# Recurrent attention beside a two-layer MLP: the next batch's scores and state products inside a batch's burst

### What does this kernel compute?

```python
def _attn_ref(r, k, v, w, u):
    ...
    for t in range(S):
        kt, vt, rt = (k[:, :, t], v[:, :, t], r[:, :, t])
        cur = np.einsum('bhd,bhe->bhde', u[None] * kt, vt)
        y[:, :, t] = np.einsum('bhd,bhde->bhe', rt, state + cur)
        state = w[None, :, :, None] * state + np.einsum('bhd,bhe->bhde', kt, vt)

def _moe_ref(x, w_in, w_out):
    h = x @ w_in
    g = h * (1.0 / (1.0 + np.exp(-1.702 * h)))
    return g @ w_out

def _moe2_ref(x, w_in, w_out):
    h = x @ w_in
    sp = np.where(h > 20.0, h, np.log1p(np.exp(np.minimum(h, 20.0))))
    return (h * np.tanh(sp)) @ w_out
```

### Which lines change?

Batches 9 to 23 lose their own place for scores and state products: they are computed inside the burst of the batch before (8 to 22), between the two parts of `before`. On VectorE the low part of x comes first in such a burst, then the whole work for the next batch, with `step` ahead of the second `select_sub`. Scores of the second half of the heads move to other columns of `b_bank`, and the second state product moves from `b_bank` to `y_bank`. Four small mask copies of the start go from VectorE to ScalarE. Batch 8 keeps its own place at the start of tile 1.

```diff
+MERGED = 2 * B
-SCORES = [{0: 2, 4: 3, 9: 4, 12: 5, 16: 6, 19: 7}] + [{3 * b: (t + 1) * B + b for b in range(B)} for t in range(1, NT - 1)] + [{}] * (NT + 1)
+SCORES = [{0: 2, 4: 3, 9: 4, 12: 5, 16: 6, 19: 7}, {0: MERGED}] + [{}] * (2 * NT - 2)
...
-            return (a_bank, b_bank)[sub][0:PR_ROWS, HP * SUB:HP * (SUB + D)].rearrange("p (h e) -> p h e", h=HP)
+            return (a_bank, y_bank)[sub][0:PR_ROWS, HP * SUB:HP * (SUB + D)].rearrange("p (h e) -> p h e", h=HP)
+
+        def sub_scores(half):
+
+            return (a_bank[:, 0:HP * SUB], b_bank[:, HP * SUB:2 * HP * SUB])[half]
...
-                    dve.wait_ge(y_done, B)
                 dve.wait_ge(ds_done, n + 1)
+                dve.wait_ge(y_done, n)
...
-            def later_attention(n):
+            def later_first(n):
 
                 age(n)
                 select_sub(n, 0)
+                step(n)
+
+            def later_rest(n):
+
                 select_sub(n, 1)
-                step(n)
                 if n < (NT - 1) * B:
                     age_again(n)
                 diagonal(n)
...
                 if s in BURST[t]:
-                    x_lo_part(BURST[t][s])
+                    n = BURST[t][s]
+                    ahead = MERGED <= n < NT * B - 1
+                    x_lo_part(n)
+                    if ahead:
+                        later_first(n + 1)
+                        later_rest(n + 1)
...
+            def score_halves(n, opens):
+
+                e = buffers(n)
+                for hp in range(HP):
+                    for sub in range(2):
+                        for half, p0 in enumerate((0, ODD)):
+                            own = slice(sub * SUB, (sub + 1) * SUB)
+                            pe.matmul(sub_scores(half)[sub * SUB:(sub + 1) * SUB, hp * SUB:(hp + 1) * SUB], e.rk[p0:p0 + D, 1, hp, own],
+                                      e.rk[p0:p0 + D, 0, hp, own], start=opens or half == 0, stop=True, skip_group_check=True)
...
-                for turned in (1, 0):
-                    for hp in range(HP):
-                        for half, p0 in enumerate((0, ODD)):
-                            sub = half ^ turned
-                            of = half_way if sub else state_at(n)
-                            ins = pe.matmul(y_part(hp, half, sub), of[p0:p0 + D, hp, :], e.rk[p0:p0 + D, 0, hp, sub * SUB:(sub + 1) * SUB],
-                                            start=turned == 1 and hp < 2, stop=False, skip_group_check=True)
-                    if turned:
-                        ins.then_inc(turned_done, 1)
-                        pe.wait_ge(turned_done, n - B + 1)
-
-            def update_halves(n):
+                before_part(n, 1).then_inc(turned_done, 1)
+                if ahead:
+                    pe.wait_ge(r_dec, n - B + 2)
+                    update_halves(n + 1, False)
+                pe.wait_ge(turned_done, n - B + 1)
+                if ahead:
+                    score_halves(n + 1, False)
+                    pe.wait_ge(ds_done, n + 2)
+                before_part(n, 0)
```

More of the change, by code:

```diff
@@ L792, in first_state, with masks_of_halves @@
                 act.activation(state[:, n], own_update(n), ACT.Copy).then_inc(state_new, 1)
+            def masks_of_halves():
+                for p0 in (0, SUB):
+                    for to, of in ((mask_sub, mask), (ident_sub, ident)):
+                        act.activation(to[p0:p0 + SUB, :], of[p0:p0 + SUB, p0:p0 + SUB], ACT.Copy).then_inc(sub_masks, 1)
             def attention(t, s):
@@ L879, in tile @@
                         pad(EARLY + s // 5)
+                    if t == 0 and s == 5:
+                        act.wait_ge(pattern, 4)
+                        masks_of_halves()
                     if t == 0 and s == max(BURST[0]) + 1:
@@ L1067, in select_sub @@
                     dve.wait_ge(sub_masks, 4)
-                    dve.wait_ge(y_done, B)
                 dve.wait_ge(ds_done, n + 1)
-                dve.tensor_tensor(amat_sub[:, half], scores_of(n)[half][:, 0:HP * SUB].rearrange("p (h t) -> p h t", h=HP),
+                dve.wait_ge(y_done, n)
+                dve.tensor_tensor(amat_sub[:, half], sub_scores(half).rearrange("p (h t) -> p h t", h=HP),
                                   mask_sub.rearrange("p (o t) -> p o t", o=1).broadcast_to([P, HP, SUB]), ALU.mult).then_inc(sel_done, 1)
@@ L1162, in attention @@
                     else:
-                        later_attention(SCORES[t][s])
+                        later_first(SCORES[t][s])
+                        later_rest(SCORES[t][s])
                 if s in BURST[t]:
-                    x_lo_part(BURST[t][s])
+                    n = BURST[t][s]
[4 more added lines that the diff above has]
+                        later_rest(n + 1)
             def split_g(g):
@@ L1216, in tile @@
                         decay_k(3)
-                        masks_of_halves()
                     if t == 0 and s in (3, 7):
@@ L1312, in scores @@
                 if n >= B:
-                    for hp in range(HP):
-                        for sub in range(2):
-                            for half, p0 in enumerate((0, ODD)):
-                                own = slice(sub * SUB, (sub + 1) * SUB)
-                                pe.matmul(banks[half][sub * SUB:(sub + 1) * SUB, hp * SUB:(hp + 1) * SUB], e.rk[p0:p0 + D, 1, hp, own],
-                                          e.rk[p0:p0 + D, 0, hp, own], start=True, stop=True)
+                    score_halves(n, True)
                     return
@@ L1360, in before @@
             def before(n):
-                e = buffers(n)
+                ahead = MERGED <= n < NT * B - 1
                 if n < (NT - 1) * B:
@@ L1367, in before, with before_part, update_halves @@
                 pe.wait_ge(xlo_done, n)
-                for turned in (1, 0):
-                    for hp in range(HP):
-                        for half, p0 in enumerate((0, ODD)):
-                            sub = half ^ turned
-                            of = half_way if sub else state_at(n)
-                            ins = pe.matmul(y_part(hp, half, sub), of[p0:p0 + D, hp, :], e.rk[p0:p0 + D, 0, hp, sub * SUB:(sub + 1) * SUB],
-                                            start=turned == 1 and hp < 2, stop=False, skip_group_check=True)
-                    if turned:
-                        ins.then_inc(turned_done, 1)
-                        pe.wait_ge(turned_done, n - B + 1)
-            def update_halves(n):
+                before_part(n, 1).then_inc(turned_done, 1)
[7 more added lines that the diff above has]
+                before_part(n, 0)
+            def before_part(n, turned):
+                e = buffers(n)
+                for hp in range(HP):
+                    for half, p0 in enumerate((0, ODD)):
+                        sub = half ^ turned
+                        of = half_way if sub else state_at(n)
+                        ins = pe.matmul(y_part(hp, half, sub), of[p0:p0 + D, hp, :], e.rk[p0:p0 + D, 0, hp, sub * SUB:(sub + 1) * SUB],
+                                        start=turned == 1 and hp < 2, stop=False, skip_group_check=True)
+                return ins
+            def update_halves(n, opens):
                 e = buffers(n)
@@ L1388, in update_halves @@
                             ins = pe.matmul(sub_update(sub)[p0:p0 + D, hp, :], e.ks[s0:s0 + SUB, 2 * hp + half, :],
-                                            e.vs[s0:s0 + SUB, 2 * hp + half, :], start=True, stop=True)
+                                            e.vs[s0:s0 + SUB, 2 * hp + half, :], start=opens or sub == 0, stop=True, skip_group_check=True)
                 ins.then_inc(ds_done, 1)
@@ L1427, in attention @@
                     if SCORES[t][s] >= B:
-                        update_halves(SCORES[t][s])
+                        update_halves(SCORES[t][s], True)
                 if s in BURST[t]:
```

### Where does the old version spend its time?

One profiled execution on the slowest core, in us unless ns is written; L12 is line 12 of the kernel. 1 busy time (PEld: TensorE's weight loads), 2 busy tenths in 40 slices (PEclk: granted clock), 3 DMA queues, 4 the chain that ended last, 5 costly groups with the idle time before them and its releaser, 6 DMA issues.

```text
span 863.2 us, 15989 instructions
## 1 busy us (share of the span) xinstructions
PE 851.8 (99%) x6427; PEld 705.1 (82%) x6427; DVE 365.6 (42%) x567; ACT 368.7 (43%) x681; POOL 230.1 (27%) x218
## 2 busy tenths in 40 slices
PE   9999999999999999999999999999999999999998
PEld 8988787788788778778888888888888888888886
DVE  7854436515443552532353433333433333333333
ACT  4634232232223222322565744446644447544444
POOL 5868404222231332221374420003120003100000
PEclk9999999999999999999999999999999999999999
DMA  9554304222330422221233000000100000100001
GB/s 267 167 192 115 95 11 114 72 65 65 93 87 17 120 75 65 63 68 32 80 105 101 15 2 0 1 1 1 74 0 1 1 0 1 74 1 0 1 1 73
DMA packets 38298, 49.92 MB, mean 58 GB/s; under 512 B 5937, under 2 KB 30514, under 8 KB 38226
## 3 DMA queue, kind: packets, MB, share of 16 engines
q1 hardware_dynamic: 37696, 48.72, 19.4%
q10 hardware_dynamic: 530, 0.20, 0.1%
HBM read 36.11 MB, written 4.72 MB: 47 GB/s over the span
## 4 chain that ended last, share of the span: by engine, by line
PE 95%; DVE 2%; issue 1%; POOL 1%; ACT 0%; DVEq 0%; POOLq 0%; ACTq 0%
PE h L1458 23%; PE acc L1486 22%; PE h L1530 21%; PE acc L1633 11%; PE pair L1633 8%; PE a_bank L1633 4%; PE pair L1373 2%; PE a_bank L1317 1%; PE pair L1356 1%; DVE arena L1142 1%; PE a_bank L1388 1%; PE a_bank L1322 0%; DVE arena L1120 0%; PE acc L1295 0%; PE pair L1388 0%
## 5 line engine op out<-in xcount | busy, mean ns | idle before, releaser
L1458 PE MATMUL h<-xs,win_hi 128*128 128x512 f32 (+1 forms) x636 | 179.0, 379 | 3.3 <-DVE g_lo L1174 3.3
L1174 DVE TENSOR_TENSOR g_lo<-h,g_hi 128x512 fp32r<-128x512 f32 (+1 forms) x106 | 67.7, 639 | 214.8 <-ACT g_hi L809 214.6
L1458 PEld LDWEIGHTS h<-xs,win_hi 128*128 128x128 f32 x636 | 112.3, 189 | 24.8 <-issue 4.0
L1246 DVE TENSOR_TENSOR g_lo<-arena,g_hi 128x512 fp32r<-128x512 f32 (+1 forms) x97 | 67.0, 691 | 133.1 <-ACT g_hi L936 133.1
L805 ACT ACTIVATE h<-h 128x512 f32<-128x512 f32 (+1 forms) x106 | 57.5, 542 | 132.3 <-PE h L1458 129.1
L809 ACT ACTIVATE g_hi<-h 128x512 fp32r<-128x512 f32 (+1 forms) x106 | 59.1, 557 | 126.1 <-PE acc L1486 125.4
L1238 DVE TENSOR_TENSOR arena<-h,arena 128x512 f32<-128x512 f32 (+1 forms) x97 | 66.4, 686 | 102.7 <-ACT arena L949 85.9
L933 ACT ACTIVATE arena<-arena 128x512 f32<-128x512 f32 (+1 forms) x97 | 60.9, 628 | 93.6 <-DVE arena L1238 93.6
L602 POOL TENSOR_TENSOR arena<-arena 112x1024 f32<-112x1024 f32 x20 | 48.2, 2408 | 190.8 <-DMA arena<-in_rk 186.0
L949 ACT ACTIVATE arena<-h 128x512 f32<-128x512 f32 x96 | 56.6, 589 | 80.7 <-PE h L1530 80.3
L1486 PE MATMUL acc<-g_hi,wout_hi 128*128 128x512 f32 (+1 forms) x318 | 85.1, 370 | 0.0
(11 more groups left out here) (178 smaller groups left out, 1380.2 us busy)
## 6 DMA issues: line engine op xcount, KB each, us to landing
mid<-in_wts SPq DMA_DIRECT2D x24, 384.0 KB, 6.2
arena<-in_rk SPq DMA_DIRECT2D x46, 192.0 KB, 3.4
xs<-xt SPq DMA_DIRECT2D x117, 48.0 KB, 2.0
arena<-in_k SPq DMA_DIRECT2D x22, 192.0 KB, 3.6
arena<-in_r SPq DMA_DIRECT2D x22, 192.0 KB, 3.8
arena<-in_v SPq DMA_DIRECT2D x22, 192.0 KB, 3.7
arena<-in_wts SPq DMA_DIRECT2D x8, 384.0 KB, 3.3
out<-mid SPq DMA_DIRECT2D x4, 768.0 KB, 3.3
```

The lines of the kernel that those rows point to most:

```text
L1174: dve.tensor_tensor(g_lo[:, g % 2, cols], h_cols(g), f32(g_hi[:, g % 2, cols]), ALU.subtract).then_inc(glo_done, 1)
L1246: dve.tensor_tensor(g_lo[:, g % 2, cols], h_of(n)[:, cols], f32(g_hi[:, g % 2, cols]), ALU.subtract).then_inc(glo_done, 1)
L1458: ins = pe.matmul(hb, w[:, f, kd, :], x_part(lo, par, kd)[:, c0:c1], start=i + kd == 0, stop=i == 2 and kd == KD - 1)
```

### What were the times without the change?

| | |
|---|---|
| time, median of 3 runs | 863.61 us (862.48 to 864.11) |
| profiled execution: time, span | 865.2 us, 863.2 us |
| PE busy | 851.8 us, 99% |
| VectorE (DVE), ScalarE (ACT), GpSimd (POOL) busy | 365.6, 368.7, 230.1 us |
| mean granted TensorE clock | 0.997 |
| chain that ended last | PE 95%, DVE 2%, issue 1%, POOL 1% |
| PE idle before L1458, put down to `g_lo` of L1174 | 3.3 us |

### What happened to the run time?

Faster: a run takes 1.3% less time than it did.

| | before | after |
|---|---|---|
| median | 863.57 us (862.48 to 864.11, 4 runs) | 851.81 us (850.76 to 852.71, 4 runs) |
| ratio | | 0.9865 (0.9847 to 0.9883) |
| span of the profiled execution | 863.2 us | 849.2 us |
| span up to the low part of batch 7 | 96.46 us | 91.21 us |
| from there to the low part of batch 23 | 305.71 us | 296.96 us |

The kernel is 11.8 us faster, twice what was forecast. The profiled execution of the kernel before is its longest (865.2 us; all its other runs took 861.4 to 864.5 us), so its 14.0 us over after are too many, and the excess lies in the first stretch. A slip ahead of the prediction: the place called batch 12's there, at 268 us, is batch 16's.

What follows compares the result with a forecast made beforehand. TensorE was taken to bound the kernel; 3.0 us for 15 places plus 3.5 us for drains, less about 1 us for added shape changes and semaphores, gave 5.5 to 6 us off: 858.0 us, range 855.8 to 861.6.

Steps and rivals of the forecast that it cites:

- TensorE's own stream is what counts: Whole kernel where the change acts: TensorE is busy 99% of the span, so only time leaving its own stream counts.
- A place of its own for the scores costs 0.20 us over its products: TensorE, 15 places removed: late starts of 0.09 and 0.11 us at the changes between large and small matmuls, 3.0 us off.
- The wait of a burst for its own first part costs 0.235 us: TensorE, weight load waiting for the first part of `before` to drain: state products fill it in 15 bursts, 3.5 us off.
- A deduction of 1 us for new changes of shape within the burst: TensorE within the merged bursts: added changes between shapes and semaphores take about 1 us from the gain.
- The mask copies are small and off the path: Four mask copies: small and not on TensorE's path, with no time put down for them.
- VectorE's longer block just fits: VectorE after the low part of x: 3.14 us of next-batch work fits the 3.35 us idle before the next `g_lo`.
- The rival, a stall of 0.6 us a burst: VectorE's longer block meets GpSimd's decays, late `g_lo` stalls TensorE 0.6 us in 15 bursts: about 867 us; slower, chance 0.05.

### Why was the prediction wrong?

Forecast were 858.0 us, range 855.8 to 861.6, and faster. Faster it was, by 11.8 us and not 5.6: 851.81 us.

**The main cause.** TensorE's stream lost 15 changes from large to small matmuls and back, and 15 waits for its own drain. With the merged bursts alone, the mask copies left where they were, the kernel took 853.90 us, ratio 0.9897 (0.9879 to 0.9914): 9.1 of the 11.2 us that the whole change gave against the same base of 862.99 us (11.8 against 863.57). The period of a batch, from one low part of x to the next on VectorE, fell from 15.03 to 14.35 us. The smaller rest, 1 to 2 us, came from the four mask copies that VectorE no longer makes. The forecast failed by its sizes, two prices on TensorE of which both were read too low, and by one term put at nothing.

**That TensorE's own stream is what counts: right.** From the low part of batch 7 to that of batch 23, where the bursts merged, the span fell by 8.75 us and PE's busy time by 8.79 us, with the same 3201 matmul records, and TensorE waited for no `g_lo` there. From the last batch's low part to the end both kernels took 461.03 us.

**A place of its own for the scores costs 0.20 us over its products: mis-sized, 0.34 to 0.39 us.** I read the late start of the first small matmul (0.09 us) and of the first large one after them (0.11 us). With one large matmul put into the middle of each merged burst, the period rose by 0.39 us, and the kernel took 857.05 us; what merging gave less the price of the drain is 0.34 us. So 15 places were 5.1 to 5.9 us and not 3.0. What I missed is behind the starts: the next large matmul is late as well (two take 0.57 us for 0.45), and the first four small ones are slower than the rest (0.27 us each for 0.22). The Trainium skill, "TensorEngine Tiling (Array Packing)", section "Key Properties", says that a change of the tiling mode, not just of the tile, drains TensorE; the trace agrees as far as a loss at such a change goes, with 0.43 us from a large matmul among small ones to the next start, beside 0.23 us in the stream, and 0.04 us at most between small ones of 48 and 64 rows.

**The wait of a burst for its own first part costs 0.235 us: mis-sized, 0.34 us.** The mechanism was right: with the wait moved ahead of the state products, so that nothing fills it, the kernel took 855.98 us, 4.2 us more than after, and idle time of 3.5 us was back. But the period rose by 0.34 us, 5.1 us for 15 and not 3.5. The next product started 0.27 us later, not 0.235, and the products behind it ran later still; why is not shown.

**A deduction of 1 us for new changes of shape within the burst: not settled.** From state products to scores and back to `before` the starts follow within 0.04 us. The prices of a place and of a drain, each measured by a run of its own, add up to 0.73 us a batch, and merging gave 0.68, 10.2 us for 15. The 0.05 us between them, 0.75 us for 15, could be this deduction; the runs do not tell it from the spread of the two prices. What was lost besides is a single gap of 1.4 us after the burst of batch 9, put down to issue, which the sum did not have.

**The mask copies are small and off the path: wrong.** They took 5.28 us on VectorE and 0.82 us on ScalarE, and TensorE stood still 1.98 us for the `g_lo` behind them. The page of before had said it: L1142 on VectorE held about 1% of the chain that ended last, and waits of TensorE for `g_lo` were listed with 3.3 us, 1.98 us of them this one. Moved alone they gave a ratio of 0.9986 (0.9976 to 0.9996), 1.2 us; put back into the kernel after, they cost 2.1 us. So this term was 1 to 2 us and not nothing. The Trainium skill, "SBUF — State Buffer", section "Who interferes with whom", says that a VectorE instruction with two SBUF inputs contends with a GpSimd instruction that reads SBUF, while ScalarE has ports of its own. The trace agrees as far as it goes: GpSimd was busy 4.93 of 5 us beside the copies on VectorE, which took 1.01 to 2.33 us each, and ScalarE's took 0.24 to 0.26 us each with GpSimd busy too. No run took GpSimd away, so its part in the 5.28 us is not shown by itself.

**VectorE's longer block just fits: right, by luck in part.** Its work for the next batch took 3.02 us (286.91 to 289.93) and `g_lo` still waited for ScalarE. The 3.14 us of the forecast were read where GpSimd was idle, as it was in five of these sixteen batches of the kernel before; in the other eleven the first operation of the block alone took 1.33 to 3.31 us. With the low part behind that work instead of ahead of it, the kernel took 853.24 us; the intervals overlap, and the period inside a tile stayed at 14.34 us. The rival, a stall of 0.6 us a burst by the meeting with GpSimd, did not come: behind a burst GpSimd now started 3.2 to 4.2 us after the low part of x had, when the block, over after 3.63 us, was done or nearly so, and the age operation that had taken 2.80 us took 0.35 us. The forecast gave no reason why the two would miss each other.

### What carries over to other kernels?

Where TensorE is full, count how often its stream changes between large and small matmuls, and price a change by the period of the whole pattern, not by the first start on each side; a drain likewise costs more than its idle row. Put independent products behind a wait of the engine for itself. A line that holds even 1% of the chain that ended last is on the path, however small its operands. A stall's price is taken from several runs and not from the one that was profiled, and a block's length from all its instances and not from one: another engine's work may lie beside most of them.

### What did the runs show of the hardware that was not expected?

- The four mask copies of 64x64 took 5.28 us on VectorE beside a busy GpSimd, in two different kernels, and 0.82 us on ScalarE, 1.3 us and 0.2 us each.
- The same TensorE stall of 1.98 us was followed by a stretch of 5 us with a mean granted clock of 0.66 in one execution and of 1.00 in another.
- A place of small matmuls between large ones cost 0.34 to 0.39 us beyond its products, and TensorE's wait for its own matmuls 0.34 us where its idle row says 0.235.
- An operation of 112x192 on VectorE took 0.35 us with GpSimd idle and 2.80 us across a GpSimd operation of 2.39 us.
- All kernels with merged bursts but the one with a large matmul in the burst's middle had a single gap of 1.2 to 1.6 us in or right after the burst of batch 9, which no wait explains; the kernels with separate places had none there. What it is stays open: none of the runs isolates it.
